# The experts' inner rows transposed by VectorE and SBUF-to-SBUF transfers instead of TensorE

## The diff under test

For slots 2 to the last but one, TensorE no longer transposes hs. VectorE turns its 32x32 blocks in one transpose instruction into a new tile "turned". ScalarE requests four transfers that regroup "turned" into a new tile "spread": each takes 32 partitions of 4 KB and lays them over 128 partitions of 1 KB, so that partition 4f + j of each block of 128 takes what column 32j + f of the block held. ScalarE and VectorE then take dh and dl from "spread" in SBUF instead of from PSUM. The rows of the second weight matrix are laid out by the host in the same interleaved order. Slots 0, 1 and the last keep TensorE's transposes, and write hs interleaved so that they fit the new order of the weights.

```diff
@@ -172,6 +172,34 @@
 
         hs = cen
         yb = x2
+
+
+        turned = sb("turned", [P, FF], f32)
+        spread = sb("spread", [P, FF], f32)
+
+        def grouped(k0):
+
+            return spread[:, :].rearrange("p (g k t) -> p g k t", g=4, k=KF)[:, :, k0:k0 + 4, :]
+
+        def by_group(x):
+
+            return x.rearrange("p k (g t) -> p g k t", g=4)
+
+        def strips(x):
+
+            return x.rearrange("p (k j f) -> p k j f", k=4, j=4)
+
+        def interleaved(x):
+
+            return x.rearrange("p (k f j) -> p k j f", k=4, j=4)
+
+        def on_array(s, last=False):
+
+            return last or isinstance(s, int) and s < TABLED
+
+        def moved(s):
+
+            return s - TABLED + 1
         xg = [prob[:, :, :].rearrange("p h t -> p (h t)"), xg1[:, :]]
         xg_second = stage[:, 1, 0, :]
 
@@ -239,6 +267,7 @@
         tx_tp, tx_hi, tx_lo, m1, h0_ev, h1_ev = sems("tx_tp tx_hi tx_lo m1 h0_ev h1_ev")
         g0_tp, g1_tp, g0_hi, g1_hi, g0_lo, g1_lo = sems("g0_tp g1_tp g0_hi g1_hi g0_lo g1_lo")
         y_ev, y_half = sems("y_ev y_half")
+        turned_d, spread_in = sems("turned_d spread_in")
         out_st = [sem(f"out_st{i}") for i in range(4)]
 
         block = ctx.enter_context(nc.Block())
@@ -771,7 +800,7 @@
                     i.then_inc(mm2_done, 1)
                 if final(has):
                     hidden_half(s, 1)
-                elif has(0):
+                elif has(0) and on_array(s):
                     hidden(s)
             slot_steps(pe, slot, 1)
 
@@ -915,26 +944,47 @@
                 act.wait_ge(tx_tp, s + 1)
                 copy(xh[:, :, :], quad(S_ps), tx_hi)
 
-            def relu(s):
+            def relu(s, last=False):
 
                 act.wait_ge(m1, s + 1)
-                act.activation(hs[:, 0:HALF], H_ps[:, 0:HALF], ACT.Relu).then_inc(h0_ev, 1)
-
-            def hidden_low(s):
-
-                act.wait_ge(g0_tp, s + 1)
-                copy(dh[:, 0:4, :], quad(X_ps), g0_hi)
-
-            def hidden_up(s):
-
-                act.wait_ge(g1_tp, s + 1)
-                copy(dh[:, 4:8, :], quad(T1), g1_hi)
+                if on_array(s, last):
+                    if last:
+                        act.wait_ge(turned_d, moved(s) - 1)
+                    act.activation(interleaved(hs[:, 0:HALF]), strips(H_ps[:, 0:HALF]), ACT.Relu).then_inc(h0_ev, 1)
+                else:
+                    at_least(act, turned_d, moved(s) - 1)
+                    act.activation(hs[:, 0:HALF], H_ps[:, 0:HALF], ACT.Relu).then_inc(h0_ev, 1)
+
+            def hidden_low(s, last=False):
+
+                if on_array(s, last):
+                    act.wait_ge(g0_tp, TABLED + 1 if last else s + 1)
+                    copy(dh[:, 0:4, :], quad(X_ps), g0_hi)
+                else:
+                    act.wait_ge(spread_in, moved(s) * 64)
+                    copy(by_group(dh[:, 0:4, :]), grouped(0), g0_hi)
+
+            def hidden_up(s, last=False):
+
+                if on_array(s, last):
+                    act.wait_ge(g1_tp, TABLED + 1 if last else s + 1)
+                    copy(dh[:, 4:8, :], quad(T1), g1_hi)
+                else:
+                    act.wait_ge(spread_in, moved(s) * 64)
+                    copy(by_group(dh[:, 4:8, :]), grouped(4), g1_hi)
 
             def hidden(s):
 
                 at_least(act, mm2_done, NT + s)
                 hidden_low(s)
                 hidden_up(s)
+
+            def spread_hidden(s):
+
+                wait_alone(act, turned_d, moved(s), passed)
+                wait_alone(act, g1_lo, s, passed)
+                for g in range(4):
+                    act.dma_start(spread[:, g * (FF // 4):(g + 1) * (FF // 4)], turned[g * 32:(g + 1) * 32, :]).then_inc(spread_in, 16)
 
             def scaled(c, u, has):
                 s = c * 4 + u
@@ -986,18 +1036,20 @@
                 s = c * 4 + u
                 if has(0):
                     hidden(s - 1)
-                    relu(s)
+                    relu(s, final(has))
                 else:
                     act.wait_ge(mm2_done, NT + s - 1)
-                    hidden_up(s - 1)
+                    hidden_up(s - 1, True)
                 if has(1):
                     rows(s + 1)
+                if has(0) and not final(has):
+                    spread_hidden(s)
                 mid, end = piece_bounds(act, s, has)
                 if has(0):
                     split_pieces(act, *mid, raw_in, 16, high)
                 if final(has):
                     act.wait_ge(y_half, 1)
-                    hidden_low(s)
+                    hidden_low(s, True)
                 if has(-1):
                     scaled(c, u, has)
                 if has(0) or has(1):
@@ -1226,21 +1278,44 @@
                 dve.wait_ge(tx_hi, s + 1)
                 less(xl[:, :, :], quad(S_ps), xh[:, :, :], tx_lo)
 
-            def relu(s):
+            def relu(s, last=False):
 
                 dve.wait_ge(m1, s + 1)
-                at_least(dve, g1_tp, s)
-                dve.tensor_scalar(hs[:, HALF:], H_ps[:, HALF:], 0.0, None, ALU.max).then_inc(h1_ev, 1)
-
-            def hidden_low(s):
+                if on_array(s, last):
+                    if not last:
+                        at_least(dve, g1_tp, s)
+                    else:
+                        dve.wait_ge(turned_d, moved(s) - 1)
+                    dve.tensor_scalar(interleaved(hs[:, HALF:]), strips(H_ps[:, HALF:]), 0.0, None, ALU.max).then_inc(h1_ev, 1)
+                else:
+                    dve.wait_ge(g1_tp, TABLED)
+                    at_least(dve, turned_d, moved(s) - 1)
+                    dve.tensor_scalar(hs[:, HALF:], H_ps[:, HALF:], 0.0, None, ALU.max).then_inc(h1_ev, 1)
+
+            def turn(s):
+
+                dve.wait_ge(h0_ev, s + 1)
+                dve.wait_ge(h1_ev, s + 1)
+                at_least(dve, spread_in, (moved(s) - 1) * 64)
+                dve.transpose(turned[:, :].rearrange("p (j k t) -> p k j t", j=4, k=KF), hs[:, :].rearrange("p (k j f) -> p k j f", k=KF, j=4)).then_inc(turned_d, 1)
+
+            def hidden_low(s, last=False):
 
                 dve.wait_ge(g0_hi, s + 1)
-                less(dl[:, 0:4, :], quad(X_ps), dh[:, 0:4, :], g0_lo)
-
-            def hidden_up(s):
+                if on_array(s, last):
+                    less(dl[:, 0:4, :], quad(X_ps), dh[:, 0:4, :], g0_lo)
+                else:
+                    dve.wait_ge(spread_in, moved(s) * 64)
+                    less(by_group(dl[:, 0:4, :]), grouped(0), by_group(dh[:, 0:4, :]), g0_lo)
+
+            def hidden_up(s, last=False):
 
                 dve.wait_ge(g1_hi, s + 1)
-                less(dl[:, 4:8, :], quad(T1), dh[:, 4:8, :], g1_lo)
+                if on_array(s, last):
+                    less(dl[:, 4:8, :], quad(T1), dh[:, 4:8, :], g1_lo)
+                else:
+                    dve.wait_ge(spread_in, moved(s) * 64)
+                    less(by_group(dl[:, 4:8, :]), grouped(4), by_group(dh[:, 4:8, :]), g1_lo)
 
             def hidden(s):
 
@@ -1355,10 +1430,12 @@
                 s = c * 4 + u
                 if has(0):
                     hidden(s - 1)
-                    relu(s)
+                    relu(s, final(has))
+                    if not final(has):
+                        turn(s)
                 else:
                     dve.wait_ge(mm2_done, NT + s - 1)
-                    hidden_up(s - 1)
+                    hidden_up(s - 1, True)
                 if has(1):
                     rows(s + 1)
 
@@ -1547,7 +1624,7 @@
     for name, order in (("q", (3, 0, 1, 5, 2, 4)), ("k", (3, 0, 1, 5, 2, 4)), ("v", (3, 0, 1, 4, 2, 5))):
         laid[name] = inputs[name].reshape(UN, 2, H, NCH, CH, D).transpose(order).reshape(NT * P, H * CH)
     first = inputs["moe2_w1"].reshape(NE, KD, P, FF)
-    second = inputs["moe2_w2"].reshape(NE, KD, 2, P, DM).transpose(0, 1, 3, 2, 4).reshape(NE, KD, P, FF)
+    second = inputs["moe2_w2"].reshape(NE, KD, 2, 4, P // 4, DM).transpose(0, 1, 4, 3, 2, 5).reshape(NE, KD, P, FF)
     laid["moe_g_ln"] = inputs["moe_g_ln"].reshape(KF, P).T
     gates = np.concatenate([inputs["moe2_w_gate"], inputs["moe2_w_output_gate"]], axis=1)
     laid["gates"] = gates.reshape(KD, P, 2 * NE).transpose(1, 0, 2).reshape(P, KD * 2 * NE)
```

## What the kernel has to compute

```python
def _moe2_ref(x, w_gate, w_output_gate, w1, w2):     # x [4608, 512], w1 [8, 512, 1024], w2 [8, 1024, 512]
    logits = x @ w_gate
    e_idx = np.argmax(logits, axis=1)
    ...                                              # gate_w: softmax value of the chosen expert; eom: a sigmoid gate
    for e in range(E):
        mask = e_idx == e
        h = np.maximum(x[mask] @ w1[e], 0.0)         # the inner rows, 1024 wide
        ye = h @ w2[e]
        out[mask] = gate_w[mask, None] * eom[mask, e, None] * ye

def reference(**kwargs):
    attn_out = _attn_ref(...)                        # attention within chunks of 64 tokens
    x = np.ascontiguousarray(attn_out.transpose(0, 2, 1, 3)).reshape(B * S, H * D)
    x = _moe_ref(x=x, ...)                           # 512 -> 1024, softmax and layer norm, -> 512
    return _moe2_ref(x=x, ...)
```

## The kernel as it stood

| | |
|---|---|
| time, median | 1028.43 us |
| span of the profiled execution | 1027.2 us |
| TensorE busy, whole span | 98% |
| VectorE, ScalarE, GpSimd busy, whole span | 54%, 39%, 24% |
| 700 to 800 us: TensorE, VectorE, ScalarE, GpSimd busy | 100.00, 36.15, 34.63, 21.74 us |
| same stretch: granted TensorE clock, DMA engines busy | 1.00, 0.32 |
| chain that ended last | 94% TensorE, 2% DMA |
| transposes of hs into X_ps and T1, 540 us to the end | 312 instructions, first at 547.3, last at 1013.8 us |

### One profiled run, no edit

The page is one execution under the profiler, slowest core; times in us unless marked ns, Lnnn a source line. Parts: engine busy times, 40 slices in busy tenths (PEclk is TensorE's granted clock), DMA queues, the critical chain, the costliest instruction groups (busy, mean ns, idle before and its releaser), DMA issues.

```text
span 1027.2 us, 24297 instructions
## 1 busy us (share of the span) xinstructions
PE 1010.6 (98%) x7343; PEld 839.0 (82%) x7344; DVE 551.4 (54%) x1143; ACT 396.3 (39%) x732; POOL 250.7 (24%) x457
## 2 busy tenths in 40 slices
PE   7999999999999999999999999999999999999997
PEld 5888888888888888888878888888888888888885
DVE  6886767677676767676547444233333432442521
ACT  6544443444443444434333334243343322432421
POOL 5681312112121212021323222212222222222211
PEclk9999999999999999999999999999999999999999
DMA  9352222222111222210014445233232431331110
GB/s 323 133 186 84 84 81 76 83 83 83 54 60 63 83 83 83 73 63 31 23 52 155 154 141 164 82 114 123 74 121 94 128 116 41 106 119 60 40 35 31
DMA packets 41602, 97.17 MB, mean 95 GB/s; under 512 B 8254, under 2 KB 8382, under 8 KB 41536
## 3 DMA queue, kind: packets, MB, share of 16 engines
q1 hardware_dynamic: 32000, 75.28, 22.1%
q0 software_dynamic: 9248, 20.70, 6.3%
q10 hardware_dynamic: 288, 0.27, 0.1%
HBM read 76.66 MB, written 20.60 MB: 95 GB/s over the span
## 4 chain that ended last, share of the span: by engine, by line
PE 94%; DMA 2%; issue 1%; DVE 1%; ACT 1%; SPq 0%; POOL 0%; POOLq 0%; ACTq 0%; DVEq 0%
PE H_ps L479 39%; PE Y_ps L479 39%; PE X L471 8%; PE S L471 3%; PE X L626 2%; PE S L610 2%; PE L_ps L597 1%; DMA stage<-in_moe_w_in 1%; PE L_ps L479 1%; DMA stage<-in_experts 0%; DMA xg<-x_rows,slot_rec 0%; POOL route_table L1463 0%; DMA route_table<-rec,posi 0%; DVE wx L1017 0%; ACT wx L803 0%
## 5 line engine op out<-in xcount | busy, mean ns | idle before, releaser
L479 PE MATMUL Y_ps<-wx,dh 128*128 128x512 f32 (+1 forms) x1184 | 375.9, 398 | 0.4 <-DVE dl L1017 0.4
L479 PE MATMUL H_ps<-wx,xh 128*128 (+1 forms) x960 | 262.8, 395 | 0.4 <-DVE xl L1017 0.2
L479 PEld LDWEIGHTS Y_ps<-wx,dh 128*128 128x128 f32 x1184 | 214.2, 188 | 41.1 <-DVE dl L1017 1.1
L479 PE MATMUL Y_ps<-wx,dl 128*128 128x512 f32 (+1 forms) x592 | 231.6, 391 | 0.0
L479 PEld LDWEIGHTS H_ps<-wx,xh 128*128 128x128 f32 x960 | 175.6, 188 | 34.6 <-issue 0.8
L479 PE MATMUL H_ps<-wx,xl 128*128 (+1 forms) x480 | 148.0, 390 | 0.0
L1017 DVE TENSOR_TENSOR dl<-X,dh 128x512 fp32r<-128x512 f32 x152 | 97.7, 684 | 90.4 <-ACT dh L785 89.9
L1017 DVE TENSOR_TENSOR wx<-stage,wx (+1 forms) x58 | 70.4, 1225 | 119.3 <-ACT wx L983 119.3
L479 PEld LDWEIGHTS Y_ps<-wx,dl 128*128 128x128 f32 x592 | 111.1, 188 | 24.6
L479 PEld LDWEIGHTS H_ps<-wx,xl 128*128 128x128 f32 x480 | 90.1, 188 | 19.1
L785 ACT ACTIVATE dh<-X 128x512 fp32r<-128x512 f32 x152 | 81.9, 592 | 10.5 <-PE X L471 6.1
(11 more groups left out here) (215 smaller groups left out, 1141.7 us busy)
## 6 DMA issues: line engine op xcount, KB each, us to landing
stage<-in_experts SPq DMA_DIRECT2D x64, 512.0 KB, 3.5
stage<-in_q SPq DMA_DIRECT2D x36, 256.0 KB, 3.8
stage<-in_v SPq DMA_DIRECT2D x36, 256.0 KB, 3.4
x_rows<-x SPq DMA_DIRECT2D x36, 256.0 KB, 2.5
stage<-in_k SPq DMA_DIRECT2D x35, 256.0 KB, 4.6
stage<-in_moe_w_out SPq DMA_DIRECT2D x4, 512.0 KB, 6.7
stage<-in_moe_w_in SPq DMA_DIRECT2D x3, 512.0 KB, 7.0
slot_rec<-route_table POOLq DMA_DIRECT2D x40, 2.0 KB, 2.5
```

Of the source, the lines that this page charges most:

```text
L479: i = pe.matmul(acc[:, c0:c0 + HALF], x[:, kk, :], w(part, kk * cols + c0), start=first and x is hi and part == 0, stop=last and x is lo)
```

## A guess before measuring

TensorE was taken to bound the expert stage at 12.24 us a slot; 37 slots saving 0.89 us each gave 33 us, less perhaps 1 us for late slots, so 996 us was forecast, range 990 to 1012.

## Measured

New time over old: 1.0255, so slower.

The kernel after takes 1054.82 us (median of four runs, 1050.18 to 1059.29) against 1028.43 us before (four runs, 1028.3 to 1028.86): a ratio of 1.0255, 95% interval 1.0221 to 1.0289. It is 26.4 us slower, where 32 us faster was forecast.

A forecast was written before the change was run, and what follows sets the result against it.

The forecast's parts named there:

- TensorE's gain: Expert stage, slots 2 to 38: eight transposes fewer on TensorE save 0.89 us a slot, 33 us in all.
- The parts of the chain: Per slot: rectifier 0.7, block transposes 1.3, four requests 2.4, landing at most 4.6, copy 0.6, subtraction 0.7 us.
- The landing: Arrival of the four regrouping transfers after their requests: at most 4.6 us, by the slowest 256 KB load.
- the chain of one slot: Rectifier through subtraction on ScalarE, VectorE and DMA: 10.3 us, 1.2 us within the room available, hidden in most slots.
- a gap of 11.5 us: Room per slot from the end of H_ps(s) to the first product of Y(s), less the 0.9 us saved.
- a few late slots: Slots where the added work does not hide, costing perhaps 1 us together.
- The way to the other side: Transfers take 7 us, ScalarE copies one weight piece late: 13.8 us, about 1080 us total; chance of slower 0.11.

## Looking back

### Why the prediction was wrong

**The main cause.** The four requests on ScalarE, with the register reads that then had to come behind them, pushed ScalarE's weight pieces, scaled output and copies so far back that ScalarE's and VectorE's in-order work closed into a loop of about 13 us in two slots of three, against the 11.35 us that TensorE needs. With only the register reads moved ahead of the requests, everything else unchanged, the kernel took 1013.01 us instead of 1054.82. With one request of the same bytes in place of four, in rows of 4 KB and not regrouped, it took 1010.83 us. Neither part is enough by itself: with SyncE making the requests and ScalarE keeping its wait for VectorE's turn and its reads behind it, TensorE was busy 100.00 us from 700 to 800 us, where the kernel after has 91.62. That kernel still took 1034.09 us, because SyncE came late to the requests in the first slots.

**TensorE's gain: right.** The prediction put 0.89 us on each of 37 slots, 33 us in all. The undisturbed slots take 11.34 to 11.37 us against 12.24, 0.9 us less. With the transfers left out altogether the kernel took 1002.21 us, 26 us below before, so some 7 us of the 33 would have been missing even then.

**The parts of the chain: mostly right.** The block transpose was put at 1.3 us and took 1.25; the four requests were put at 2.4 us and took 2.55. The landing was allowed 4.6 us. In one slot in which the copy did wait for it, the last request ended at 792.47 and the copy began at 796.17, 3.7 us later, so it was less than that.

**The step that failed: the chain of one slot, put at 10.3 us against a gap of 11.5 us, with a few late slots "worth perhaps 1 us together".** TensorE waited 41.3 us in the expert stage, 36.1 of them for Y_ps. The prediction followed one slot's data through rectifier, turn, requests, landing, copy and subtraction, and let "ScalarE also carries some two weight pieces of 1.06 us a slot in that gap, but mostly while the transfers fly" go uncharged. It reasoned from the engines being "about a third busy". Both statements were wrong for the same reason. ScalarE does its work in order, and its requests, register reads and waits are not in the busy share. In a slow slot it waited for the turn until 776.95, requested until 779.51, read registers and branched until 782.16, and had 2.5 us of pieces and output to compute before dh at 784.64. Then VectorE's own piece held dl back to 786.50, and the first product of Y_ps started at 787.59. From VectorE's rectifier at 774.74 that is 12.85 us instead of 10.3. Of the 2.5 us more, 1.3 lie between the start of dh and that of dl (1.86 us, put at 0.6: VectorE's piece), 0.5 between the last request and dh (5.13 us of ScalarE's own work, where the landing had been put at 4.6), and the rest is spread over the other terms.

The trace of before already showed the missing term: 1.72 us without computation between xh (which ended at 764.01) and the next piece (765.74). It had been harmless there, with no wait for the turn and no requests ahead of it:

```profile
763.42 0.59 ACT L785 ACTIVATE xh<-S 128x512 fp32r<-128x512 f32 x1
...
765.74 1.06 ACT L983 ACTIVATE wx<-stage  x1 [1.72 <-issue]
```

**A delay did not stay in its slot.** VectorE's dl stands in front of its next rectifier, so a late dl makes the next turn late: behind that slot ScalarE rectified at 785.69 and VectorE, held by dl, at 787.70, and the turn stood behind both. The prediction compared one pass of the data with one slot and didn't close this loop.

**The way to the other side.** The prediction named transfers that take 7 us as the strongest way to a slower kernel, with a chance of 0.11 for slower. The side came true and the reason didn't. With the copies reading the turned tile and the landing ignored, the kernel still took 1054.92 us. One half of that way was right: ScalarE reaches the copy late, behind weight pieces.

**What the moved bytes cost.** Four requests of 2 KB each, at the same place, took 1039.55 us; with all bytes it is 1054.82. So 15 us go with the bytes, partly through the gathered rows, which came later for TensorE (6.9 us of waits against 2.0). The prediction had nothing for that. The rest of the bytes' share isn't resolved. With the requests in a better place the same bytes did little harm: with them behind ScalarE's middle weight pieces and slot 2 left on TensorE, the kernel took 1004.89 us, some 3 us more than with no transfers at all, and 1005.30 us with the landing ignored.

**The clock** had a part that the prediction had nothing for: 8 us at most, as an estimate. In the profiled run after, the granted clock was 0.91 of its upper level (2.4 GHz) in four stretches of 20 us, from 560, 620, 820 and 980 us, where before had 1.00. In each of them TensorE had stood idle (busy 16.05 to 18.05 us of 20), and each has one of the longest slots (14.60 to 15.88 us). From 540 us on the same number of Y_ps products took 325.9 us of TensorE's time, against 317.9 before. The low clock came with the waiting; no run separates the two.

The Trainium skill, in Perfetto Trace Analysis, Identifying the Most-Contended Engine, says to go by the occupancy percentage for ScalarE and VectorE when looking for the bottleneck, and calls it a fair measure of how close they are to roofline. Here that share didn't find the engine that held the kernel: ScalarE was 34% busy from 700 to 800 us (33.67 us). In DMA: Bandwidth & Descriptors, Issuing engines are not separate DMA queues, the Trainium skill says that the sequencer's time to start a DMA is usually small beside the DMA. Here it was not: four starts took 2.55 us, 22% of a slot, where one request of 512 KB landed 3.1 us after its start (median), and with one in place of four, in larger rows, the kernel took 44 us less.

### What to carry to other kernels

Before giving an engine a wait and a few requests, write down its whole order for one iteration, with register reads, branches and requests at the lengths that the gaps in its timeline show, and close the loop over the engines; a small busy share says nothing of it. Put register reads ahead of a wait, so that they run in its shadow (1013.01 us), and put the requests behind short work that is ready anyway: the same instructions in another order took 1007.67 us instead of 1054.82. Moving requests to an engine that looks idle moves the question to that engine's order; SyncE and GpSimd were both late with them here.

### What the runs showed of the hardware

- Starting a 128 KB transfer took ScalarE 0.63 us, a 2 KB one 0.61 us, and one of 512 KB straight across 128 partitions 0.49 us (medians): in these three the start's price is by request, hardly by bytes. GpSimd's took 0.58 us for 128 KB.
- Three register reads of SBUF and the branches behind them left 1.7 to 1.8 us in which ScalarE computed nothing where they followed an instruction that was still computing, and 2.65 us where they followed requests. With the reads moved ahead 0.66 us of that were left, so the three reads are about 2.0 us (an estimate). ScalarE's requests can start while its last instruction still computes (726.01 against an end of 726.76).
- VectorE's transpose of all 32x32 blocks of 128x1024 f32 took 1.25 us, hardly more than a subtraction of the same size (1.23 us).
- A wait put down to an experts' load (106.4 us in all) fell to 5.7 us when other requests left ScalarE, with the loads unchanged, and stayed at 106.3 us when those requests stayed and moved only 2 KB each. The label told what came last, not the cause.
